# Stage 1 of a fused attention and MoE kernel as one straight program, with the last four tiles of y kept in SBUF

## The edit

- The hardware loop of stage 1 is gone: tiles 0 to 10 are written out by `one_tile`, and tile 11 and the change of stage are a new list of calls on every engine.
- y's tiles 8 to 11 are not stored: ScalarE scales them where they lie (`normalise_kept`) and TensorE turns them there. Tiles 0 to 7 still go through DRAM, one or two tiles earlier; their scaling moves from VectorE to ScalarE (`normalise_y`).
- The first weights have a buffer of their own (`w0_raw`) and are loaded in tile 4. Their additions (`sum_w0`) and those of y (`sum_y`) move from GpSimd to VectorE; for block 0 and the first weights they stand in tiles 5 to 7.
- ScalarE (`copy_out`) takes the 12 copies of the first group's output sums from VectorE.
- The even tiles' bias is read from `bias` directly, so GpSimd's copy of it is left out.

The lists of each engine's calls, cut to the core:

```diff
-        turn_at = {(7, 0): 0, (7, 1): 1, (8, 0): 2, (8, 1): 3, (11, 3): 4}
-        round_w_at = {(11, 0): (0, 1, 2, 3), (11, 2): (4, 5, 6)}
-        NORMALISE_AT = {(6, 3): 0, (7, 3): 1, (10, 3): 2, (11, 2): 3}
+        turn_at = {(5, 0): 0, (5, 1): 1, (6, 1): 2, (6, 2): 3, (9, 0): 4, (9, 1): 5, (10, 1): 6, (10, 2): 7}
+        normalise_at = {(5, 0): 0, (6, 1): 1, (8, 3): 2, (10, 1): 3}
+        sum_w_at = {(5, 1): P7, (5, 2): P5, (5, 3): P6, (6, 0): P3}
+        sum_y_at = {(6, 3): P7, (7, 0): P5, (7, 1): P6, (7, 2): P4}
+        newton_y_after = {3: (0,), 4: (1,), 7: (2,), 8: (3,), 9: (4,), 10: (5,), 11: (6, 7)}
...
             for t in range(tiles):
-                if t == tiles - 1:
-                    newton_y(4)
                 newton(t)
-                if t % 2 == 0 and t + 4 < tiles:
-                    set_bias(t + 4)
...
-                if t == 7:
-                    sum_y(0)
-                if t == 9:
-                    newton_y(3)
-                    sum_w(0)
-
-            sum_y(1)
-            newton_y(5)
-            sum_y(2)
+                for g in newton_y_after.get(t, ()):
+                    newton_y(g)
             sum_w(1)
...
+            def normalise_kept(tt):
+                act.wait_ge(y_newton_steps, Y_NEWTON_STEPS * (KEPT // 2 + tt - KEPT + 1))
+                act.wait_ge(y_copied, tt + 1)
+                nc.scalar.activation(kept(tt), kept(tt), ACT.Copy, scale=rstd[:, 1, tt:tt + 1]).then_inc(yn_ready, 1)
...
+            def copy_out(b, i):
+                act.wait_ge(down_ready, 4 * b + i + 1)
+                nc.scalar.activation(out_acc[:, 4 * b + i], o_ps[i % 2], ACT.Copy).then_inc(out_copied, 1)
...
+            def sum_y(b, i):
...
+                if b == 1:
+                    dve.wait_ge(hidden_ready, N1 * tiles)
+                if b == 2:
+                    dve.wait_ge(y_ready, tiles)
+                if i == P7:
+                    dve.wait_ge(yt_scaled, 4 * (b + 1))
+                    nc.vector.tensor_tensor(added[:, P7], y22, y12, ALU.subtract).then_inc(yt_summed, 1)
...
+            def sum_w0(i):
...
+                if i == P7:
+                    dve.wait_ge(w2_loaded, 32)
+                    nc.vector.tensor_tensor(added[:, 0], g1, v1, ALU.subtract).then_inc(w2_summed, 1)
...
             def add_out(j, b, i):
+                if is_first(j):
+                    return
```

VectorE and TensorE at the change of stage (the lists end where blocks 2's first step begins):

```diff
-            with dve.Fori(LOOP_FROM // 2, LOOP_TO // 2) as i:
-                for even in range(2):
-                    one_tile(2 * i + even, even)
-            for t in range(LOOP_TO, tiles):
-                one_tile(t, t % 2)
+            normalise_x(last)
+            split_x(last, last % 2)
+            for i in (P1, P2, P6):
+                split_w(0, i)
+            scale_of_y(5)
+            apply_norm(10)
+            max_hidden(last, 0)
+            for i in (P5, P7, P4, P3):
+                split_w(0, i)
+            max_hidden(last, 1)
+            split_ln(10, 0)
+            gate_hidden(last)
+            split_ln(10, 1)
+            measure_hidden(last)
+            take_variance(last)
+            sum_y(1, P7)
+            sum_y(1, P5)
+            split_y(1, 0)
+            split_y(1, 1)
+            scale_of_y(6)
             gate_1(0)
+            sum_y(1, P6)
+            sum_y(1, P4)
             sum_u2(0)
+            apply_norm(last)
...
-            ffn_out(tiles - 2, range(4, 6))
-            turn_y(5)
-            ffn_out(tiles - 2, range(6, 8))
-            turn_y(6)
+            ffn_out(9, range(4, 8))
+            ffn_in(last, last % 2, 0, range(0, KM))
+            ffn_in(last, last % 2, 1, range(0, KM))
+            turn_ln(10, 0)
             widen(0, 0, P1)
-            turn_y(7)
+            turn_ln(10, 1)
+            ffn_out(10, range(0, 4))
+            turn_y(8)
+            ffn_out(10, range(4, 8))
+            turn_y(9)
             widen(0, 0, P2)
             widen(0, 0, P6)
             widen(0, 0, P5)
-            turn_ln(tiles - 1, 0)
+            turn_ln(last, 0)
             widen(0, 0, P7)
-            turn_ln(tiles - 1, 1)
+            turn_ln(last, 1)
             widen(0, 0, P4)
-            ffn_out(tiles - 1, range(0, 4))
-            turn_y(8)
-            ffn_out(tiles - 1, range(4, 8))
+            ffn_out(last, range(0, 8))
+            turn_y(10)
             widen(0, 0, P3)
-            widen(0, 1, P1)
-            turn_y(9)
-            for i in (P2, P6, P5, P7):
+            for i in (P1, P2, P6, P5):
                 widen(0, 1, i)
-            turn_y(10)
+            turn_y(11)
+            widen(0, 1, P7)
             narrow(0, 0, 0)
-            turn_y(11)
             narrow(0, 0, 1)
```

More of the change, by code:

```diff
@@ L123, in fused_kernel @@
         sum_sq = sbuf(whole, "sum_sq", [P, tiles])
-        rstd = sbuf(whole, "rstd", [P, 4, 2])
-        rstd_bits = sbuf(whole, "rstd_bits", [P, 2, 2], I32)
+        rstd = sbuf(whole, "rstd", [P, 4, tiles])
+        rstd_bits = sbuf(whole, "rstd_bits", [P, 2, tiles], I32)
         with ExitStack() as early:
@@ L173, in fused_kernel @@
             gated = sbuf(one, "gated", [P, ff1])
+            with ExitStack() as early:
+                rel_i = sbuf(early, "rel_i", [P, 2, WIN], I32)
+                key_i = sbuf(early, "key_i", [P, 2, WIN], I32)
             ln_hi = sbuf(one, "ln_hi", [P, K1, P], F32R)
@@ L191, in fused_kernel @@
             yt_hi, yt_lo = [None] * blocks, [None] * blocks
[L193 to L197, removed]
+            yt_hi[1] = sbuf(two, "yt1_hi", [P, PRODUCTS, 2, HALF_T], F32R)
+            with ExitStack() as early:
+                y1_sums = sbuf(early, "y1_sums", [P, PRODUCTS, 2, HALF_T])
+            yt_lo[1] = sbuf(two, "yt1_lo", [P, PRODUCTS, 2, HALF_T], F32R)
             down_hi = sbuf(two, "down_hi", [P, 2, model], F32R)
@@ L204, in fused_kernel @@
             val = sbuf(two, "val", [P, BANK])
+            acts = sbuf(two, "acts", [P, 2, 2, 2, HALF_T], F32R)
+            sbuf(two, "unused", [P, (nc.sbuf_bytes_remaining - in_front_of_spare) // 4])
+            yt_hi[0] = sbuf(two, "yt0_hi", [P, PRODUCTS, 2, HALF_T], F32R)
             with ExitStack() as early:
[L206 to L210, removed]
+                y0_sums = sbuf(early, "y0_sums", [P, PRODUCTS, 2, HALF_T])
+            yt_lo[0] = sbuf(two, "yt0_lo", [P, PRODUCTS, 2, HALF_T], F32R)
             y_in_0 = sbuf(two, "y_in_0", [P, 2, model])
-            place_y(2)
+            yt_hi[2] = sbuf(two, "yt2_hi", [P, PRODUCTS, 2, HALF_T], F32R)
+            with ExitStack() as early:
+                y2_sums = sbuf(early, "y2_sums", [P, PRODUCTS, 2, HALF_T])
+            yt_lo[2] = sbuf(two, "yt2_lo", [P, PRODUCTS, 2, HALF_T], F32R)
             out_acc = sbuf(two, "out_acc", [P, tiles, model])
@@ L328, in fused_kernel @@
         AHEAD = 1
-        LOOP_FROM, LOOP_TO = 2, tiles - 6
+        last = tiles - 1
         DRAIN = 2
@@ L488, in load_y @@
             def load_y(u):
-                if u == 1 or u == 2:
+                if u >= 1:
                     sp.wait_ge(yt_ready, 2 * u)
[L491 to L494, removed]
                 if u >= 1:
@@ L574, in one_tile @@
                 for p in range(pairs):
-                    first = known(t) and t == 0
+                    first = t == 0
                     if first and p == 0:
                         finish_x(t, general)
-                    if is_tile(a + 1) and not (known(t) and t < 0 and p < 2):
+                    if is_tile(a + 1) and not (t < 0 and p < 2):
                         load_qk(a + 1, p)
@@ L581, in one_tile @@
                         finish_x(t, general)
-                if known(t) and t < 0:
+                if t < 0:
                     load_block(sp, 1)
@@ L585, in one_tile @@
                     load_v(a + 1, even)
-                if is_tile(t - DRAIN):
+                if 0 <= t - DRAIN < KEPT:
                     store_y(t - DRAIN, even)
-                if known(t) and t < 1:
+                if t < 1:
                     load_block(sp, t + 3)
-                if known(t) and 6 <= t <= 8:
-                    load_y(t - 6)
-                if known(t) and t == 10:
+                if t == 4:
+                    load_y(0)
                     load_w(0)
-                if known(t) and t == 11:
-                    load_y(3)
-            for t in range(-AHEAD, LOOP_FROM):
+                if t in (5, 8, 9):
+                    load_y({5: 1, 8: 2, 9: 3}[t])
+            for t in range(-AHEAD, last):
                 one_tile(t, t % 2)
-            with sp.Fori(LOOP_FROM // 2, LOOP_TO // 2) as i:
-                for even in range(2):
-                    one_tile(2 * i + even, even)
-            for t in range(LOOP_TO, tiles):
-                one_tile(t, t % 2)
-            load_y(4)
+            finish_x(last, general)
             load_down(0)
             load_w(1)
-            store_y(tiles - 2, 0)
-            store_y(tiles - 1, 1)
-            load_y(5)
             load_down(1)
@@ L834, in scale_y @@
```

(161 more changed lines are left out.)

293 lines of the change are left out of this document (135 added, 158 removed).

## The program it belongs to

```python
# q, k, v: (2, 8, 768, 64); n_global 8, n_local 96
scores = q @ k^T / 8;  bias = -slope[head] * dist
keep = (key < n_global) | ((rel >= 0) & (rel < n_local))
a = softmax(where(keep, scores + bias, -1e9));  x = a @ v     # 1536 tokens x 512

h = x @ w_in                                                  # 512 -> 1024
s = h * softmax(h)
y = ((s - mean(s)) / sqrt(var(s) + 1e-6) * g_ln) @ w_out      # 1024 -> 512

yn = y / sqrt(mean(y * y) + 1e-6) * rms_g
g, val = yn @ w_gate, yn @ w_val                              # 512 -> 1536 each
out = (g * sigmoid(g) * val) @ w_down                         # 1536 -> 512
```

## Where the time went without the edit

| | |
|---|---|
| time, median of 3 runs | 586.93 us (586.19 to 586.95) |
| the profiled execution's own time | 585.97 us |
| its span, first to last instruction | 584.2 us |
| TensorE busy | 539.8 us, 92% |
| VectorE busy | 453.6 us, 78% |
| ScalarE busy | 283.5 us, 49% |
| GpSimd busy | 143.8 us, 25% |
| mean granted TensorE clock | 0.977 of full speed |

### Profiler output for the unedited kernel

One profiled execution on the slowest core, in us unless ns is written; L12 is line 12 of the kernel. 1 busy time (PEld: TensorE's weight loads), 2 busy tenths in 40 slices (PEclk: granted clock), 3 DMA queues, 4 the chain that ended last, 5 costly groups with the idle time before them and its releaser, 6 DMA issues.

```text
span 584.2 us, 10632 instructions
## 1 busy us (share of the span) xinstructions
PE 539.8 (92%) x3481; PEld 462.2 (79%) x3481; DVE 453.6 (78%) x949; ACT 283.5 (49%) x625; POOL 143.8 (25%) x259
## 2 busy tenths in 40 slices
PE   1796999999998999995979799999999999999997
PEld 1565777777776777774879799999999999999996
DVE  4769878877986878885797977787697787787765
ACT  3668566776677687743755422332242242242221
POOL 4541222123233343334624503003003003000000
PEclk9996899999999999996999899999999999999999
DMA  8656343443354253021412021001102102100013
GB/s 216 196 149 182 109 122 83 127 126 109 89 169 137 77 160 106 4 89 54 143 38 73 1 70 40 1 8 66 37 1 72 36 0 72 36 0 1 6 68 144
DMA packets 24833, 46.99 MB, mean 80 GB/s; under 512 B 2908, under 2 KB 9064, under 8 KB 24792
## 3 DMA queue, kind: packets, MB, share of 16 engines
q1 hardware_dynamic: 24480, 46.48, 26.9%
q10 hardware_dynamic: 312, 0.01, 0.0%
HBM read 40.18 MB, written 6.29 MB: 80 GB/s over the span
## 4 chain that ended last, share of the span: by engine, by line
PE 72%; DVE 17%; issue 4%; POOL 3%; ACT 2%; DMA 1%; DVEq 0%; ACTq 0%; SPq 0%; POOLq 0%
PE hidden L459 9%; PE hidden L460 9%; PE hidden L461 9%; PE turned L459 3%; PE turned L461 3%; PE turned L460 3%; PE mixed L1554 3%; PE scores_a L460 3%; PE scores_a L459 3%; PE scores_b L459 3%; PE scores_b L461 3%; PE scores_b L460 3%; PE scores_a L461 3%; PE turned L1539 2%; PE scores_a L1526 2%
## 5 line engine op out<-in xcount | busy, mean ns | idle before, releaser
L890 ACT ACTIVATE acts<-gate 128x512 fp32r<-128x512 f32 x36 | 22.8, 634 | 130.0 <-DVE gate L1343 120.6
L794 ACT ACTIVATE probs_t<-turned 116x512 f32<-116x512 f32 x48 | 28.7, 597 | 58.5 <-PE turned L1539 58.5
L459 PE MATMUL hidden<-down_hi,acts 128*128 128x512 f32 x144 | 56.5, 393 | 0.0
L460 PE MATMUL hidden<-down_lo,acts 128*128 128x512 f32 x144 | 56.5, 392 | 0.0
L461 PE MATMUL hidden<-down_hi,acts 128*128 128x512 f32 x144 | 56.3, 391 | 0.0
L1358 DVE TENSOR_TENSOR out_acc<-hidden,out_acc 128x512 f32<-128x512 f32 x60 | 41.4, 690 | 11.8 <-PE hidden L461 10.3
L784 ACT ACTIVATE probs<-logits,neg_max 128x232 f32<-128x232 f32 x96 | 45.6, 480 | 6.0 <-DVE neg_max L1185 6.0
L459 PE MATMUL hidden<-in_hi,xt_hi 128*128 128x512 f32 x96 | 44.3, 461 | 1.1 <-DVE xt_lo L1208 0.9
L459 PE MATMUL turned<-yt_hi,w_hi 128*128 128x256 f32 x144 | 41.3, 287 | 3.5 <-DVE yt_lo L1290 3.5
L733 POOL TENSOR_TENSOR sums<-w_raw 128x512 f32<-128x512 f32 x5 | 6.9, 1383 | 142.9 <-DMA w_raw<-w_val 142.9
L461 PE MATMUL turned<-yt_hi,w_lo 128*128 128x256 f32 x144 | 41.1, 286 | 0.0
(11 more groups left out here) (185 smaller groups left out, 1663.3 us busy)
## 6 DMA issues: line engine op xcount, KB each, us to landing
qk_raw<-qk_pairs SPq DMA_DIRECT2D x96, 180.0 KB, 3.2
v_in<-v_windows SPq DMA_DIRECT2D x12, 448.0 KB
y_spill<-y_out SPq DMA_DIRECT2D x12, 256.0 KB, 4.2
y_in<-y_spill SPq DMA_DIRECT2D x6, 512.0 KB, 4.7
w_raw<-w_gate SPq DMA_DIRECT2D x6, 512.0 KB, 3.7
w_raw<-w_val SPq DMA_DIRECT2D x6, 512.0 KB, 4.7
down_raw<-w_down SPq DMA_DIRECT2D x6, 512.0 KB, 3.7
out<-out_acc SPq DMA_DIRECT2D x12, 256.0 KB, 2.0
```

Of the source, the lines that this page charges most:

```text
L459: pe.matmul(acc, hi, other_hi, start=first, stop=False)
L460: pe.matmul(acc, hi, other_lo, start=False, stop=False)
L794: nc.scalar.activation(probs_t[:, p % 2], turned[0:HALF, :], ACT.Copy).then_inc(probs_t_ready, 1)
L890: nc.scalar.activation(act_hi[:, half].rearrange("p f n -> p (f n)"), gate[:, half], ACT.Copy).then_inc(act_rounded, 1)
```

## A guess before measuring

TensorE was taken to bound the kernel before and after, through its idle time and clock: 586.9 - 18.1 + 1 - 0.5 + 2.5 = 571.8 us. Predicted 572 us, 8 times in 10 between 567 and 578.5 us.

## Timing with the edit

The edit saved 3.1% of the run time.

The changed kernel takes 568.11 us, median of 4 runs (567.91 to 569.49), against 586.91 us (586.19 to 586.95): a ratio of 0.9686, 95% interval 0.9667 to 0.9706, 18.8 us. The profiled execution took 568.13 us and its span is 566.3 us, 17.9 us less than before. The start of its page: busy time of each engine, then the span in 40 slices.

The account below looks back on a forecast made before the run.

Parts of the forecast that it names:

- The waits and the clock, 18.1 us in reach, 2.5 us left: Stage change: TensorE's waits of 13.4 us and low-clock losses of 3.2 and 1.5 us go; 2.5 us of new waits remain.
- TensorE's three waits from 250 us on, 13.4 us: Stage change: 6.8 us for the normalised hidden row, 3.1 us for its last row's split, 3.5 us for y's third block.
- the clock's price: Behind TensorE's gaps: 8.64 us busy at clock 0.63 were said to lose 3.2 us against full clock.
- GpSimd's additions in front of Newton steps as the cause of the 6.8 us wait: Stage change: tile 10's Newton steps on GpSimd begin only after the first weights' additions, the last taking 1.60 us.
- y no longer through memory: Stage change: y's four last tiles no longer go through memory; no time of its own was given.
- Additions moved to VectorE, copies moved away: VectorE's load falls a little: Stage change: VectorE takes eight additions, 5.4 us, but gives ScalarE eight same-size copies and four multiplies.
- The risk named: Stage change: VectorE, busy 19.05 of 20 us in the last of the stretches, takes up additions of y's last two blocks.
- 1 us lost in stage 1: Stage 1: VectorE gets eight additions, 5.4 us, against eight multiplies given away; 1 us counted as lost.
- The straight program, 0.5 us: Stage 1: writing the program straight, without the hardware loop, may bring 0.5 us.

## Review

### Why the prediction was right

It forecast 572 us and a gain of 14.9 us; measured were 568.1 us and 18.8 us, inside the range of 567 to 578.5 us.

The main cause of the outcome: the calls of all engines at the change of stage were put in an order in which TensorE nearly always has a product to run while a norm is on its way. Between the split of tile 11's x and the first silu of the third block the kernel took 71.5 us before and 54.5 us after, 17.0 us of the 17.9 us of the span: TensorE's idle time there fell by 11.7 us, and its matmuls, at a clock of 1.00 instead of 0.91, took 5.2 us less. That it is the order is shown in pieces. Two parts of the order put into the kernel before gained 4.5 us, one part of the old order put back cost 2.8 us, and the additions of y's second and third block, put behind the last Newton steps in GpSimd's queue, cost some 8 us between these two marks. The other parts of the new stage change that were taken back one by one, the four tiles kept in SBUF, the copies on ScalarE and the third block's additions on VectorE, were worth 0 to 1 us each. No run has the whole old order with all else new.

- **The waits and the clock, 18.1 us in reach, 2.5 us left.** Right in kind and size: 15.6 us net were forecast, 17.0 us measured. TensorE's three waits from 250 us on, 13.4 us, gave way to waits of 2.5 us in all, and the clock that had fallen to 0.63 and 0.91 in two stretches is 1.00 in all of them. The clock was priced as a term by itself, and that held for all gaps together (5.2 us measured, 4.7 us forecast) but not for one: with the first gap alone filled by 28 matmuls that nobody reads, the clock there rose to 1.00, but the time fell by 1.1 us and not by the 3.2 us of the clock's price. The following wait stayed, at 2.8 us.
- **GpSimd's additions in front of Newton steps as the cause of the 6.8 us wait.** Half right. With GpSimd's order alone mended in the kernel before, the wait was 3.2 us; with TensorE's turns also moved behind the input product it was 0.4 us, but 1.4 and 2.5 us appeared at the next two turns, and the time fell by 4.5 us in all. Putting the head of the stage change back in its old order in the changed kernel cost 2.8 us.
- **y no longer through memory.** It was told beside the gains, and in the new order it gains nothing: with the four tiles stored and loaded back again the kernel took 568.5 us, and TensorE's wait ahead of the last turn of y stayed at 0.2 us.
- **Additions moved to VectorE, copies moved away: VectorE's load falls a little.** Its busy time fell from 453.6 to 441.1 us, and between the two marks from 56.2 to 44.9 us, more than a little, with 84 instructions in both. The copies put back on it cost about 1 us. But its load was not what mattered most. With the additions of the second and third block on GpSimd the kernel took 578.3 us, ten more, 8.1 of them between the marks, though VectorE had less to do: they stood behind the last Newton steps, ScalarE waited 4.9 us for the first of them, and the rounding of the last norm waited behind it in ScalarE's queue, for which TensorE waited 7.3 us. With only the third block's on GpSimd it took 568.8 us. The risk named was too much work on an engine; the larger one that the runs show is the place of a call in a queue.
- **1 us lost in stage 1.** Nearly not there. From the split of x of tile 5 to that of tile 11 the changed kernel takes 121.7 us, against 121.5 us in the kernel before with only its loop written out. The first additions moved back to GpSimd left the time at 569.0 us and tiles 5 to 7 at 63.1 us either way.
- **The straight program, 0.5 us.** This is the term that was mis-sized: with the loop written out in the kernel before, and nothing else, the time fell by 2.1 us and the tiles of the former loop came every 19.3 instead of 19.7 us. Why a loop costs that is open. Reading the bias in place added nothing.
- **Left out of the sum:** stage 2 became slower, by 1.6 us. Eleven steps of it, from the first silu of the last block of the second column group on, took 171.6 us (358.66 to 530.24) instead of 170.3 us (377.89 to 548.23). A group of twelve matmuls of 128x256 takes 1.44 us in all three blocks, where it took 1.42 us in the blocks 0 and 2 before. The buffers of these two blocks have moved; moving everything by 32 bytes changed nothing, so the cause is open.

By parts, the sum forecast 0.5 us more up to the split of tile 11, 15.6 us less at the change of stage and nothing behind it; measured were 2.5 us less, 17.0 us less and 1.6 us more. With the 0.9 us by which the profiled execution of before was below its median, that is 18.8 us. So 572 us came this near partly by luck: the gain of the loop and the loss in stage 2, which the sum had too small or not at all, are of like size and opposite sign.

The third block's wait of 3.5 us is gone too, but no run isolated which of the moved calls did it. It was not the third block's additions alone: with these back on GpSimd in the changed kernel there was no such wait. What the trace of before shows is VectorE and GpSimd in each other's way there: the seven splits of the third block, which take 0.68 us alone, took 1.27 us on average, five of them while GpSimd summed this block and then the next weights. In the changed kernel, whose next weights are summed only after the last split of y, they took 0.68 us. The lines are before's and after's, in groups of instructions by shape:

```profile
L1290 DVE TENSOR_TENSOR yt_lo<-out_acc,yt_hi 128x512 fp32r<-128x512 f32 x7 | 8.8, 1272 | 0.0
```

```profile
L1300 DVE TENSOR_TENSOR yt_lo<-w_raw,yt_hi 128x512 fp32r<-128x512 f32 x4 | 2.6, 680 | 0.0
L1300 DVE TENSOR_TENSOR yt_lo<-y_sums,yt_hi 128x512 fp32r<-128x512 f32 x6 | 4.0, 684 | 0.0
```

The Trainium skill, page "SBUF — State Buffer", section "SBUF: two separate sides", says that VectorE and GpSimd share a pair of ports as a lock that one instruction holds to its end, where VectorE's has two SBUF inputs and GpSimd's reads SBUF. By that rule a split may take its own time plus up to one addition, an estimate of 2.0 us from 0.68 us and the 1.29 us of an addition that started undisturbed. The trace of before agrees, with splits of up to 1.78 us beside additions of 1.6 to 1.7 us; it does not tell a lock from shared bandwidth.

### What to carry to other kernels

At a change of stage, list for each engine which result every call waits for and what stands behind it: additions moved back behind the last Newton steps cost 8 to 10 us though their engine had time. Price waits and the clock that falls after them together, and expect little from mending one place: the first gap mended gave 1 to 4.5 us, all of them 17 us. A trip through memory under which the bound engine has work cost nothing here.

### What the runs showed that was not expected

- A hardware loop of two iterations over two tiles cost 2.1 us against the same tiles written out.
- Filling a gap of TensorE raised its clock there from 0.63 to 1.00 and halved what the clock lacked around the change of stage, yet the time fell by 1.1 us only. Where in the gaps the clock falls also differs between kernels with the same waits there: 0.63 and 1.00 behind the first two gaps before, 0.74 and 0.83 with only the loop written out.
- The same products take 0.02 us longer per group of twelve matmuls (1.44 against 1.42 us) with the buffers of y's blocks at other addresses; that this is the address is only argued, as no run with the old placement of these blocks in the changed kernel was made.
